# Attention in front of two expert stages: queries double-buffered by token and head, transposed raw, exponential taken at the eviction

**Profiler page.** How to read it: one execution, slowest core, us unless ns; L and a number is a source line. 1 busy time by engine, 2 the same in 40 slices (tenths; PEclk the granted TensorE clock), 3 DMA queues, 4 the chain that set the end, 5 groups by cost and what they waited for, 6 DMA issues and landing times.

```text
span 1264.4 us, 26006 instructions
## 1 busy us (share of the span) xinstructions
PE 1107.0 (88%) x5958; PEld 921.7 (73%) x5959; DVE 655.5 (52%) x1841; ACT 454.1 (36%) x730; POOL 220.6 (17%) x305
## 2 busy tenths in 40 slices
PE   2678777678399899999999984999999999999995
PEld 1657666665278778887878873888888888888884
DVE  5687776786454766656475453421515252124521
ACT  2343344444153545344343332322424242224420
POOL 3214234334300111101010000100101011001100
PEclk9898877878699999999999997999999999999998
DMA  9665675432471552415142102512434352215420
GB/s 260 112 115 135 150 150 132 94 80 70 152 261 58 174 193 103 161 42 195 63 162 78 50 34 85 186 63 83 140 125 157 104 170 84 75 58 204 170 87 21
DMA packets 97448, 152.93 MB, mean 121 GB/s; under 512 B 44743, under 2 KB 57031, under 8 KB 97424
## 3 DMA queue, kind: packets, MB, share of 16 engines
q1 hardware_dynamic: 73632, 72.01, 21.9%
q0 software_dynamic: 22576, 80.62, 18.2%
q10 hardware_dynamic: 1216, 0.04, 0.1%
HBM read 122.86 MB, written 30.83 MB: 122 GB/s over the span
## 4 chain that ended last, share of the span: by engine, by line
PE 67%; DVE 18%; issue 8%; DVEq 2%; DMA 2%; ACT 1%; ACTq 0%; POOL 0%; POOLq 0%; SPq 0%
PE ps L1163 25%; PE ps L1146 25%; PE ps L482 5%; PE ps L1176 4%; DVE kpart L632 3%; DVE wts L1251 2%; PE ps L1139 2%; DVE w_high_place L651 2%; PE ps L514 2%; DVE xb L690 1%; PE ps L1193 1%; PE ps L524 1%; PE ps L535 1%; DMA w_high_place<-in_k 1%; DVE f_nrm L75 1%
## 5 line engine op out<-in xcount | busy, mean ns | idle before, releaser
L1163 PE MATMUL ps<-wts,hs 128*128 x1608 | 404.0, 400 | 3.8 <-DVE hs L1261 3.8
L1146 PE MATMUL ps<-wts,xs 128*128 x1608 | 381.8, 394 | 9.8 <-DVE xs L1256 5.2
L1146 PEld LDWEIGHTS ps<-wts,xs 128*128 128x128 f32 x1608 | 305.6, 190 | 75.1 <-issue 11.4
L1163 PEld LDWEIGHTS ps<-wts,hs 128*128 128x128 f32 x1608 | 293.7, 189 | 63.8 <-issue 6.3
L1256 DVE TENSOR_TENSOR xs<-ps,xs 128x512 fp32r<-128x512 f32 x69 | 47.8, 692 | 267.6 <-ACT xs L1065 267.6
L1103 ACT ACTIVATE hr<-ps 128x512 f32<-128x512 f32 x134 | 79.1, 596 | 200.6 <-PE ps L1146 200.5
L1072 ACT CAST hs<-ps 128x1024 fp32r<-128x1024 f32 x67 | 68.0, 1016 | 200.1 <-PE ps L1163 200.1
L1251 DVE TENSOR_TENSOR wts<-stage,wts 128x2048 f32 x48 | 107.9, 2289 | 27.2 <-ACT wts L1058 23.2
L250 POOL DMA_DIRECT2D stage<-in_w x52 | 39.3, 755 | 352.1 <-DVE wts L1251 337.3
L1058 ACT CAST wts<-stage 128x2048 f32 x48 | 89.3, 1914 | 0.2 <-issue 0.2
L1003 POOL DMA_INDIRECT out<-outb,idx x38 | 38.2, 1006 | 252.8 <-DVE outb L1277 195.2
(11 more groups left out here) (190 smaller groups left out, 1159.6 us busy)
## 6 DMA issues: line engine op xcount, KB each, us to landing
stage<-in_w POOLq DMA_DIRECT2D x52, 1024.0 KB, 6.4
xa<-rows SPq DMA_DIRECT2D x69, 256.0 KB, 2.7
xring<-rows SPq DMA_DIRECT2D x67, 258.0 KB, 2.8
w_high_place<-in_k SPq DMA_DIRECT2D x8, 1152.0 KB, 7.6
w_low_place<-in_q SPq DMA_DIRECT2D x8, 1152.0 KB
vaug<-in_v SPq DMA_DIRECT2D x64, 144.0 KB, 4.7
stage<-in_w SPq DMA_DIRECT2D x4, 1024.0 KB, 9.1
rows<-padrow SPq DMA_DIRECT2D x14, 258.0 KB, 2.8
```

Of the source, the lines that this page charges most:

```text
L1146: i = nc.tensor.matmul(ps[:, 1 + half, :], xs[:, a, c, :], wts[:, bass.ds(x & 1, 1), w, c * F + half * 512:c * F + half * 512 + 512].rearr ...
L1163: i = nc.tensor.matmul(ps[:, 5, :], hs[:, a, c, :], wts[:, bass.ds(x & 1, 1), w, KC * F + c * D:KC * F + (c + 1) * D].rearrange("p o n -> ...
```

**Old kernel.**

| what | before |
|---|---|
| time, median of 3 | 1269.28 us |
| the profiled execution's own time / its span | 1265.99 / 1264.4 us |
| attention stage, by the stretches of the trace | 0 to about 330 us |
| one batch in the middle of it (140 to 177 us): PE / DVE / ACT / POOL busy | 28.34 / 28.27 / 15.35 / 13.16 us of 37 |
| granted TensorE clock in that batch (1.00 is full speed) | 0.82 |
| chain that ended last, whole program: PE / DVE / DMA / ACT | 67 / 18 / 2 / 1 % |

**Reference program.**

```python
q_s = np.exp(q - np.max(q, axis=-1, keepdims=True))      # over the 64 columns
q_s = q_s / (np.sum(q_s, axis=-1, keepdims=True) + 1e-09)
k_s = np.exp(k - np.max(k, axis=2, keepdims=True))       # over the 576 tokens
k_s = k_s / (np.sum(k_s, axis=2, keepdims=True) + 1e-09)
kv = np.einsum('bhsd,bhse->bhde', k_s, v)
x = np.einsum('bhsd,bhde->bhse', q_s, kv)                # then (B * S, H * D)
x = _moe_ref(x, ...)                                     # 4608 x 512, 8 experts of 1024
return _moe2_ref(x, ...)
```

**Change tried.** The raw queries get two buffers, laid out by token and head instead of head and token, and each is loaded with one transfer per head (8 of 144 KB, with runs of 256 bytes at the target) instead of one of 1152 KB. The exponential over the whole tile and its output `eq` are gone: TensorE transposes the queries with their maximum already subtracted, and the eviction of the transposed tile from PSUM, a copy before, takes the exponential. The q load of the next batch waits for the first transpose of the present one and stands ahead of the k load on SyncE's queue; before, it stood behind k and waited for the exponential. The parts left out pass the buffer's number on.

```diff
@@ -164,9 +164,9 @@
         w2_high_place = sb("w2_high_place", [P, FC * D], F32, tmp)
         sb("w1_low_place", [P, KC * F], F32, tmp)
         w2_low_place = sb("w2_low_place", [P, FC * D], F32, tmp)
-        kb, qb = (place[0:PT, 0:H * J * DH].rearrange("p (h j d) -> p h j d", h=H, j=J)
-                  for place in (w2_high_place, w2_low_place))
-        eq = sb("eq", [PT, J, H, DH], F32, tmp)
+        kb = w2_high_place[0:PT, 0:H * J * DH].rearrange("p (h j d) -> p h j d", h=H, j=J)
+        qb = (w2_low_place[0:PT, 0:H * J * DH].rearrange("p (j h d) -> p j h d", h=H, j=J),
+              sb("qb1", [PT, J, H, DH], F32, tmp))
         ek = sb("ek", [PT, J, H, DH], F32, tmp)
         vaug = sb("vaug", [PT, J, PAIRS, 2 * DH + 1], F32, tmp)
         xb = sb("xb", [PT, 2, J, ROW], F32, tmp)
...
@@ -249,6 +249,14 @@
                 dst = stage[:, c * WCH:(c + 1) * WCH].rearrange("p (c f) -> p c f", c=4)
             eng.dma_start(dst, src).then_inc(arrived[c], 16)
 
+        def q_heads(b):
+            return [q[bass.ds(b, 1), h:h + 1, :, :].rearrange("o h (p j) d -> p (o h j) d", j=J) for h in range(H)]
+
+        def load_q(eng, src, par):
+
+            for h in range(H):
+                eng.dma_start(qb[par][:, :, h, :], src[h]).then_inc(s["q_in"], 16)
+
         def load_v(eng, b):
 
             for t in range(2):
@@ -274,7 +282,7 @@
 
         def attention_sync(sp):
             sp.dma_start(kb[:, :, :, :].rearrange("p h j d -> p h (j d)"), head_rows(k, 0)).then_inc(s["k_in"], 16)
-            sp.dma_start(qb[:, :, :, :].rearrange("p h j d -> p h (j d)"), head_rows(q, 0)).then_inc(s["q_in"], 16)
+            load_q(sp, q_heads(0), 0)
             load_v(sp, 0)
             for c in range(NCH):
                 w_load(sp, 0, c, w_first)
@@ -283,10 +291,11 @@
                 if is_at(b, B - 1):
                     return
 
+                src = q_heads(b + 1)
+                sp.wait_ge(s["tq"], J * b + 1)
+                load_q(sp, src, 1 - par)
                 sp.wait_ge(s["ek"], b + 1)
                 sp.dma_start(kb[:, :, :, :].rearrange("p h j d -> p h (j d)"), head_rows(k, b + 1)).then_inc(s["k_in"], 16)
-                sp.wait_ge(s["eq"], b + 1)
-                sp.dma_start(qb[:, :, :, :].rearrange("p h j d -> p h (j d)"), head_rows(q, b + 1)).then_inc(s["q_in"], 16)
                 sp.wait_ge(s["kv"], b + 1)
                 load_v(sp, b + 1)
 
@@ -330,10 +339,10 @@
             last_row = pool.to_reg(NR * CAP - 1)
             placed = pool.alloc_register("placed")
 
-            def subtract_qmax(b):
+            def subtract_qmax(b, par):
 
                 pool.wait_ge(s["qmax"], b + 1)
-                qv = qb[:, :, :, :].rearrange("p h j d -> p (h j) d")
+                qv = qb[par][:, :, :, :].rearrange("p j h d -> p (j h) d")
                 pool.tensor_tensor(qv, qv, qmax[:, :].unsqueeze(2).to_broadcast([PT, H * J, DH]),
                                    ALU.subtract).then_inc(s["qsub"], 1)
 
...
@@ -379,12 +388,6 @@
                 act.wait_ge(s["kv"], b)
                 nc.scalar.activation(ek[:, :, :, :].rearrange("p j h d -> p h j d"), kb[:, :, :, :],
                                      ACT.Exp).then_inc(s["ek"], 1)
-
-            def exp_q(b):
-
-                act.wait_ge(s["qsub"], b + 1)
-                act.wait_ge(s["tq"], J * b)
-                nc.scalar.activation(eq[:, :, :, :].rearrange("p j h d -> p h j d"), qb[:, :, :, :], ACT.Exp).then_inc(s["eq"], 1)
 
             act.dma_start(embn[:, :], emb).then_inc(s["emb_in"], 16)
             with nc.allow_non_contiguous_dma(reason="router columns, once"):
@@ -394,14 +397,13 @@
             act.wait_ge(s["emb_in"], 16)
             nc.scalar.activation(embq[:, :], embn[:, :], ACT.Square, accum_out=ess[:, 0:1]).then_inc(s["en"], 1)
             exp_k(0)
-            exp_q(0)
 
             def q_part(b, j):
                 act.wait_ge(s["tq"], J * b + j + 1)
                 if j >= 2:
                     act.wait_ge(s["mm"], J * b + j - 1)
-                nc.scalar.copy(eqT[:, j % 2, :, :], ps[:, 4, 0:PAIRS * PT].rearrange("p (r t) -> p r t", t=PT)
-                               ).then_inc(s["eqT"], 1)
+                nc.scalar.activation(eqT[:, j % 2, :, :], ps[:, 4, 0:PAIRS * PT].rearrange("p (r t) -> p r t", t=PT),
+                                     ACT.Exp).then_inc(s["eqT"], 1)
 
             def x_part(b, par, j):
                 act.wait_ge(s["tx"], J * b + j + 1)
@@ -442,8 +444,6 @@
                 if not first:
                     exp_logits(b - 1)
                 x_part(b, par, 3)
-                if not last:
-                    exp_q(b + 1)
                 x_part(b, par, 4)
                 x_part(b, par, 5)
 
@@ -485,14 +485,14 @@
                 if bank == 0:
                     i.then_inc(s["kv"], 1)
 
-            def q_T(b, j):
+            def q_T(b, par, j):
 
                 if j == 0:
-                    pe.wait_ge(s["eq"], b + 1)
+                    pe.wait_ge(s["qsub"], b + 1)
                 if not (is_at(b, 0) and j == 0):
                     pe.wait_ge(s["eqT"], J * b + j)
                 for r in range(PAIRS):
-                    i = nc.tensor.transpose(ps[:, 4, r * PT:(r + 1) * PT], eq[:, j, 2 * r:2 * r + 2, :].rearrange("p h d -> p (h d)"),
+                    i = nc.tensor.transpose(ps[:, 4, r * PT:(r + 1) * PT], qb[par][:, j, 2 * r:2 * r + 2, :].rearrange("p h d -> p (h d)"),
                                             ident[0:PT, 0:PT])
                 i.then_inc(s["tq"], 1)
 
...
@@ -652,10 +652,10 @@
                                   rows_of.unsqueeze(2).to_broadcast([PT, H, J, DH]),
                                   ALU.subtract).then_inc(s["ksub"], 1)
 
-            def q_max(b):
-                dve.wait_ge(s["q_in"], 16 * (b + 1))
+            def q_max(b, par):
+                dve.wait_ge(s["q_in"], 16 * H * (b + 1))
                 dve.wait_ge(s["qsub"], b)
-                dve.tensor_reduce(qmax[:, :], qb[:, :, :, :].rearrange("p h j d -> p (h j) d"), AX,
+                dve.tensor_reduce(qmax[:, :], qb[par][:, :, :, :].rearrange("p j h d -> p (j h) d"), AX,
                                   ALU.max).then_inc(s["qmax"], 1)
 
             def kv_normal(st, b):
...
```

More of the change, by code:

```diff
@@ L178, in program @@
         ksum = sb("ksum", [P, PAIRS], F32, tmp)
-        qmax = sb("qmax", [PT, H * J], F32, tmp)
+        qmax = sb("qmax", [PT, J * H], F32, tmp)
         eqT = sb("eqT", [P, 2, PAIRS, PT], F32, tmp)
@@ L230, in program @@
             "kpart", "kT", "kdiag", "kbc", "ksub", "ek",
-            "qmax", "qsub", "eq", "tq", "eqT",
+            "qmax", "qsub", "tq", "eqT",
             "kv", "kvn", "mm", "xev",
@@ L361, in body @@
                 if not is_at(b, B - 1):
-                    subtract_qmax(b + 1)
+                    subtract_qmax(b + 1, 1 - par)
                 if not is_at(b, 0):
@@ L365, in body @@
                 split0(b)
-            subtract_qmax(0)
+            subtract_qmax(0, 0)
             for c in range(2):
@@ L578, in body @@
                 first, last = is_at(b, 0), is_at(b, B - 1)
-                q_T(b, 0)
+                q_T(b, par, 0)
                 if not first:
                     logits(b - 1)
-                q_T(b, 1)
+                q_T(b, par, 1)
                 if not last:
@@ L585, in body @@
                 mm(b, 0)
-                q_T(b, 2)
+                q_T(b, par, 2)
                 mm(b, 1)
@@ L592, in body @@
                 x_T(b, par, 0)
-                q_T(b, 3)
+                q_T(b, par, 3)
                 mm(b, 2)
                 x_T(b, par, 1)
-                q_T(b, 4)
+                q_T(b, par, 4)
                 mm(b, 3)
                 x_T(b, par, 2)
-                q_T(b, 5)
+                q_T(b, par, 5)
                 mm(b, 4)
@@ L755, in attention_vector @@
             k_diag(st, 0)
-            q_max(0)
+            q_max(0, 0)
             k_subtract(0)
@@ L788, in body @@
                 if not last:
-                    q_max(b + 1)
+                    q_max(b + 1, 1 - par)
                 x_out(st, b, par, 2)
```

**Effect.** Run time went up by 7.5%.

The changed kernel takes 1363.22 us, the median of 4 runs (1357.16 to 1371.74), against 1269.19 us before: a ratio of 1.0747, 95% interval 1.0685 to 1.081. The profiled execution took 1357.16 us with a span of 1355.6 us.

The account below looks back on a forecast made before the run. It took one loop through VectorE and TensorE in the attention stage to bound the kernel. Seven late k loads at 13.5 us add 95 us to the 1269.19 us before, giving 1364 us, range 1336 to 1390.

Parts of the forecast that it names:

- the head of the loop: Attention stage: the k maximum on VectorE, 5.41 us, starts the loop that bounds a batch of about 37 us.
- two terms: SyncE's queue: k waits for q's first transpose, ending near 177.85 instead of 164.5, and for eight issues, 8.06 us.
- The sum: Attention stage: seven k loads, each 13.5 us of new wait, between about 10 and 14.5, add 95 us.
- The first q load in eight pieces: Start of the kernel: the first q load, now eight pieces, adds a microsecond or two at most.
- Taking the whole-tile exponential from ScalarE: Attention stage: removing 2.75 us a batch buys nothing; it ends near 170.0, the transposes reading it start at 177.36.
- The rival: Attention stage: the queue hides k and ScalarE's 8 x 2.75 us were on the loop, giving 1247.3 us; chance of faster 0.02.

**Why the prediction was right.**

The main cause: the load of the next k was issued behind a wait and eight issues that belong to q, in the batch read 19.2 us after its buffer had come free (236.34 against 217.11 us) instead of at once, and VectorE stood idle for it at the head of the loop that sets the time of a batch. VectorE's wait for k rose from 1.5 to 97.4 us in the profiled runs, their spans from 1264.4 to 1355.6 us, and the medians by 94.0 us. With k put back ahead of q, behind its own wait, and all the rest of the change left in, the kernel took 1267.78 us, against 1269.84 for the kernel before in the same comparison.

- **VectorE's k maximum is the head of the loop, so that a late k is paid in full.** Right. The wait for k is read from one run of each kernel; the table sets it beside the span of that same run and beside the medians:

| kernel | wait for k above the 1.5 us of before | span of that run above the 1264.4 us of before | median above before |
|---|---|---|---|
| changed | 95.9 us | 91.2 us | 94.0 us |
| changed, k ahead of q but behind the same wait | 52.4 us | 50.8 us | 47.1 us |
| before, k behind the late wait | 52.6 us | 55.7 us | 49.5 us |
| changed, q's wait moved to the last transpose of the batch before | 5.5 us | 15.1 us | 5.7 us |
| changed, k ahead of q with its own wait | 1.0 us | 0.9 us | -2.1 us (within the interval) |

Where the loss is large, the time follows the wait within some 6 us. The fourth row shows no more than that the loss is small: in its profiled run TensorE was busy for 1119.7 us against 1107.0, at a mean granted clock of 0.930 against 0.941, so most of the 15.1 us is not a wait for k.

- **k is late by two terms, the wait for q's first transpose and the eight issues.** Right, and shown apart. The kernel before with only the late wait put ahead of its k load took 1319.29 us, and the changed kernel with only the eight issues taken from in front of k 1316.9 us: about half of the loss each.
- **The sum, 7 loads of k at 13.5 us, 95 us.** The size came out, its terms less so, and that it came out within 1 us is in part luck. The 13.5 us were set by judgement between 10, with k's transfer half hidden under q's, and 14.5, with issue and landing in full; over seven loads that is 70 to 101.5 us. Eight issues were put at 8.06 us, read from v's eight in one batch of the kernel before, whose batches after the first run from 5.85 to 8.35; in the batch compared q's eight took 5.86 us. k's landing was put at 7.5 us; behind q it took 8.29 us (186.28 to 194.57), so nothing of it was hidden, and 8.5 in the median with q's eight behind it instead. One term was too large and the other too small. The wait of that batch was 13.36 us, and over the seven loads it came to 95.9 us above that of before, 13.7 us each.
- **The first q load in eight pieces adds a microsecond or two at most, and the expert stages are untouched.** Right. The first maximum of q began at 16.52 us against 16.21, and from the first load of the expert stages to the end it took 930.9 us against 929.5.
- **Taking the whole-tile exponential from ScalarE buys nothing.** Right. ScalarE's busy time fell by 20.8 us, and with k back in its place the time is that of the kernel before. The exponential at the eviction takes 479 ns, the copy took 467.
- **The rival: the queue hides k after all, and ScalarE's exponential was on the loop, which would give 1247.3 us.** It did not come. All but 0.6 us of SyncE's waiting up to 400 us is 208.3 us in seven waits for that transpose, and k stood behind each. The Trainium skill, "DMA: Bandwidth & Descriptors", section "Anatomy of one DMA — SWDGE (gpsimd) path", says that DMA engines do not wait on semaphores, and that any such wait happens on the issuing sequencer before dispatch. By that a wait holds back all that stands behind it on the queue, and the trace agrees, though the section is on GpSimd's path and the queue here is SyncE's: k's exponential ended at 217.11 us, and k was issued at 236.34.
- **TensorE's clock.** It was not in the sum. The mean granted clock fell from 0.941 to 0.911, and up to the first load of the expert stages from 0.84 to 0.77; TensorE's busy time there is 224.8 us against 226.0, so no loss is seen in the profiled run. From run to run of one kernel a longer time mostly goes with a lower clock: the changed kernel took 1357.16 us at 0.911 and 1371.74 at 0.904, the kernel before 1267.42 at 0.939 and 1277.51 at 0.929. Why the clock differs between runs stays open.

What was not tried is the exponential at the eviction or the double buffer alone; together with the new q load they cost or gain nothing beyond the interval, about 0.25% either way.

**What to carry to other kernels.**

On a queue that issues in order, a wait belongs to everything behind it: put the load first whose wait ends first, and look up for each load which wait now stands in front of it. The changed kernel took 1267.78 us with k first behind its own early wait, 1275.53 with q first behind an early wait, and 1363.22 with q first behind a late one. A load that gets a second buffer can be issued earlier; here its wait was set at the first transpose of the present batch although the last one of the batch before had already freed the buffer, and moving the wait there is what took the time to 1275.53 us with the order unchanged. Before work is taken off an engine, look whether the next user of its result was waiting for it: here the exponential ended at 170.0 us and the transposes that read it began at 177.36, 7 us later.

**What the runs showed of the hardware.**

The issue time of a transfer is not a constant. A k load issued alone took 0.33 us of SyncE's queue, right behind eight q transfers 0.57 us. Eight v transfers of 144 KB took 5.77 us with nothing in front of them but q's eight, and 13.79 us in the kernel before with k held behind the late wait, where they came right behind the two large transfers of k and q; with q's wait moved forward, the first eight of q took 14.07 us behind four weight loads. What holds the issue back was not looked into. The Trainium skill, "DMA: Bandwidth & Descriptors", section "Issuing engines are not separate DMA queues", calls the time to initiate a DMA usually small relative to the DMA itself. For one q piece the trace agrees in the main: about 0.73 us of issue (5.86 us for eight) stand against a median of 3.3 to 3.6 us until it lands. In a row the issues add up: eight pieces of 144 KB held the queue for 5.86 us, one load of the same 1152 KB for 0.33 us.
